# Query loads in runs of eight rows, and expert tiles that end at their last token

## What was changed

Queries are loaded so that each of the 128 partitions gets one run of 8 consecutive rows of one head (2 KB), where each took one row of every head (256 B pieces). A transpose then gives all heads for one row in eight; four such make one PSUM bank, and the copy to SBUF puts them in the order of tokens. QS holds two stacks for each of two tiles. The stacks are made further ahead, and GpSimd's split of the second tile's queries comes ahead of the first window. The tile of transposed x becomes single.

The last tile of an expert starts 128 rows ahead of its last token (or at its first row, if it has fewer than 128 tokens), so it covers some rows twice. The eight indirect clears are gone; the first 128 rows of every expert's region are cleared during attention instead. VectorE computes the new starts in its table of tiles, and the rows of the output follow.

```diff
@@ SyncE
-                sp.dma_start(heads(qraw[:, T % 2, :]),
-                             q[b, :, t * P:(t + 1) * P, :].rearrange("h p d -> p h d")).then_inc(q_in[T % 2], 16)
+                sp.dma_start(qraw[:, T % 2, :],
+                             q[b, :, t * P:(t + 1) * P, :].rearrange("h (g r) d -> h g (r d)", r=RUN)).then_inc(q_in[T % 2], 16)
+            def zero_region(e):
+                sp.dma_start(xs[e * REGION:e * REGION + P, :], x_all[:, ZERO, :]).then_inc(cleared_first, 16)
+                if 3 <= T <= 6:
+                    for e in range(2 * T - 5, min(2 * T - 3, E)):
+                        zero_region(e)
@@ GpSimd
             split_q(0)
+            split_q(1)
             windows(0, 0)
             windows(0, 1)
-            split_q(1)
...
-            for e in range(AHEAD):
-                clear_tail(e, zeroed)
-            clear_tail(AHEAD, zeroed_fourth)
-            pool.wait_ge(scattered, 16 * NT)
-            pool.wait_ge(tab_ready, 1)
+            pool.wait_ge(row_at_ready, 1)
...
+                if i == 1:
+                    pool.wait_ge(scattered, 16 * NT)
...
-            for e in range(AHEAD + 1, E):
-                clear_tail(e, zeroed)
@@ the stacks' copies (VectorE; ScalarE's likewise)
+        def qs_dst(v):
+            T, j = divmod(v, 2)
+            return QS[:, T % 2, :].rearrange("c (n r) -> c n r", r=RUN)[:, :, 4 * j:4 * j + 4]
+        def qs_src(j):
+            return bank[6 + j][:, :].rearrange("c (r n) -> c n r", r=4)
-                V.tensor_copy(pair(QS, v % 2), bank[7][:, :]).then_inc(qs_dve, 1)
+                V.tensor_copy(qs_dst(v), qs_src(1)).then_inc(qs_dve, 1)
@@ VectorE, the table of tiles
+            link(V.scalar_tensor_tensor(final, rank[0:1, 0, :], -float(P), thr[0:1, :, 0], ALU.add, ALU.max))
+            link(V.tensor_tensor(rise, final[:, 1:E], final[:, 0:E - 1], ALU.subtract))
...
-            link(V.tensor_scalar(row_of[0:1, :], start, float(P), None, ALU.mult))
+            link(V.tensor_tensor(gone, done, rise.unsqueeze(1).to_broadcast(tab), ALU.mult))
+            link(V.tensor_reduce(limit, gone, AX.X, ALU.add))
+            link(V.tensor_scalar(start, start, float(P), None, ALU.mult))
+            link(V.scalar_tensor_tensor(start, limit, final[:, 0:1], start, ALU.add, ALU.min))
+            V.tensor_copy(row_of[0:1, :], start).then_inc(row_at_ready, 1)
@@ VectorE, first tile
+                split_lo(0, 1, 1)
+                x_lo(1)
                 split_lo(0, 1, 2)
-                x_lo(1)
                 split_lo(0, 1, 3)
...
-            split_lo(0, 1, 1)
@@ TensorE
+                if p == 0:
+                    wait_qs(pe, 2 * T)
+                    wait_qs(pe, 2 * T + 1)
-                        last = T_.matmul(bank[u % 2][:, i * 2 * P:i * 2 * P + KEYS], QS[:, u // 2 % 2, 2 * (u % 2) + i, :],
+                        last = T_.matmul(bank[u % 2][:, i * 2 * P:i * 2 * P + KEYS], QS[:, r, (2 * p + i) * P:(2 * p + i + 1) * P],
...
-                if u % 4 == 3 and (u + 3) // 2 < STACKS:
-                    query_stack((u + 3) // 2)
+                if u % 4 == 0 and (u + 6) // 2 < STACKS:
+                    query_stack((u + 6) // 2)
```

More of the change, by code:

```diff
@@ L52, in moe_mlp_kernel @@
     KB = KEYS - KA
+    RUN = 8
     PAIRS = H // 2
@@ L147, in moe_mlp_kernel @@
         VB = ra.take("VB", [P, 2, H * D], F32)
-        XT_second = Region(ra.at).take("XT_second", [P, 2, DM], F32R)
-        xT = ra.take("xT", [P, 2, KC, P], F32)
+        XT_second = Region(ra.at - 2 * H * D * 4).take("XT_second", [P, 2, DM], F32R)
+        xT = ra.take("xT", [P, KC, P], F32)
+        mask = ra.take("mask", [P, VARIANTS, KEYS + NSUM], F32)
         KMX = Region(rest + 5 * DM * 4).take("KMX", [P, KG, 2, D], F32R)
@@ L168, in moe_mlp_kernel @@
         pick = ra.take("pick", [P, 2, E], F32)
-        zidx = ra.take("zidx", [P, E], U32)
         early_count = ra.take("early_count", [P, E], F32)
@@ L176, in moe_mlp_kernel @@
         iota_i = ra.take("iota_i", [P, MAXT + 1, E], F32)
-        iota_p = ra.take("iota_p", [P, E], F32)
         thr = ra.take("thr", [P, E, NT], F32)
@@ L189, in moe_mlp_kernel @@
         top_end = Region(raw_at)
-        QS = top_end.take("QS", [P, 2, 4, P], F32R)
+        QS = top_end.take("QS", [P, 2, H * P], F32R)
         PT = top_end.take("PT", [P, 2, 3 * P], F32)
@@ L193, in moe_mlp_kernel @@
         es = top_end.take("es", [P, 3, 2 * KEYS], F32)
-        mask = top_end.take("mask", [P, VARIANTS, KEYS + NSUM], F32)
         assert top_end.at <= 229312
@@ L254, in moe_mlp_kernel @@
         ident_ready, mask_ready, consts_ready, cleared = sem("ident_ready"), sem("mask_ready"), sem("consts_ready"), sem("cleared")
-        zero_set, zeroed, zeroed_fourth, zidx_ready = sem("zero_set"), sem("zeroed"), sem("zeroed_fourth"), sem("zidx_ready")
         emb_square, emb_log, emb_root, en_ready = sem("emb_square"), sem("emb_log"), sem("emb_root"), sem("en_ready")
@@ L263, in moe_mlp_kernel @@
         kws_in = [[sem(f"kws_in{r}{half}") for half in range(2)] for r in range(2)]
-        q_mm, qs_act, qs_dve = sem("q_mm"), sem("qs_act"), sem("qs_dve")
+        q_mm = [sem("q_mm_even"), sem("q_mm_odd")]
+        qs_act, qs_dve = sem("qs_act"), sem("qs_dve")
         s_mm, s_read, exp_done = sem("s_mm"), sem("s_read"), sem("exp_done")
@@ L272, in moe_mlp_kernel @@
         row_ready, sel_ready = sem("row_ready"), sem("sel_ready")
+        row_at_ready = sem("row_at_ready")
         scattered, cleared_first, x0_in = sem("scattered"), sem("cleared_first"), sem("x0_in")
@@ L385, in halves_of @@
             return 2 * ch + 2 if ch < PER else f // (UF // CHUNKS // 2) + 1
-        def pair(t, s):
-            return t[:, s].rearrange("p a n -> p (a n)")
         block = ctx.enter_context(nc.Block())
@@ L476, in _ @@
             sp.wait_ge(cleared, 1)
-            sp.dma_start(xs[0:P, :], x_all[:, ZERO, :]).then_inc(cleared_first, 16)
+            zero_region(0)
             load_v(0)
@@ L574, in split_q @@
                 if T >= 2:
-                    pool.wait_ge(q_mm, 2 * (T - 1))
+                    pool.wait_ge(q_mm[0], T - 1)
+                    pool.wait_ge(q_mm[1], T - 1)
                 G_.tensor_copy(qhl[:, r, :, 0, :], heads(qraw[:, r, :])).then_inc(pool_chain, 1)
@@ L638, in _ @@
             link(G_.iota(iota_e[:, :, :], pattern=[[-E, 2], [1, E]], base=0, channel_multiplier=0,
-                         allow_small_or_imprecise_dtypes=True))
-            link(G_.iota(iota_p[:, :], pattern=[[0, E]], base=0, channel_multiplier=1,
                          allow_small_or_imprecise_dtypes=True))
@@ L657, in scatter @@
                 if T == 0:
-                    pool.wait_ge(cleared_first, 16)
+                    pool.wait_ge(cleared_first, 16 * E)
                 if T == NT - 2:
@@ L662, in scatter @@
                                       in_=x_all[:, T, :], in_offset=None).then_inc(scattered, 16)
-            def clear_tail(e, done):
-                G_.indirect_dma_start(out=xs, out_offset=bass.IndirectOffsetOnAxis(ap=zidx[:, e:e + 1], axis=0),
-                                      in_=VA[:, 0, :], in_offset=None).then_inc(done, 16)
             for T in range(3, NT):
@@ L681, in _ @@
                 scatter(T)
-                if T == NT - 3:
-                    pool.wait_ge(pv_mm, PAIRS * (NT - 1))
-                    G_.memset(VA[:, 0, :], 0.0).then_inc(zero_set, 1)
             scatter(NT - 1)
-            pool.wait_ge(zero_set, 1)
-            pool.wait_ge(zidx_ready, 1)
-            for e in range(AHEAD):
-                clear_tail(e, zeroed)
-            clear_tail(AHEAD, zeroed_fourth)
-            pool.wait_ge(scattered, 16 * NT)
-            pool.wait_ge(tab_ready, 1)
+            pool.wait_ge(row_at_ready, 1)
             def load_x(i):
                 row = pool.value_load(row_of[0:1, i:i + 1], min_val=0, max_val=(E - 1) * REGION + N - P)
+                if i == 1:
+                    pool.wait_ge(scattered, 16 * NT)
                 if i >= AHEAD:
@@ L726, in _ @@
             for i in range(1, AHEAD):
-                pool.wait_ge(zeroed, 16 * AHEAD)
                 load_x(i)
-            for e in range(AHEAD + 1, E):
-                clear_tail(e, zeroed)
             for i in range(MAXT):
[L732 to L735, removed]
                 if i + AHEAD < MAXT - 1:
@@ L809, in query_stack @@
             def query_stack(v):
[L810 to L813, removed]
+                act.wait_ge(q_mm[0], v // 2 + 1)
+                if v >= 4:
+                    act.wait_ge(s_mm, H * (v // 2 - 1))
+                A_.copy(qs_dst(v), qs_src(0)).then_inc(qs_act, 1)
             key_halves(0)
@@ L843, in x_columns @@
                 act.wait_ge(x_mm, T + 1)
-                if T >= 2:
-                    act.wait_ge(lg_mm, T - 1)
-                A_.copy(pair(xT, T % 2), bank[x_bank(T)][:, :]).then_inc(xt_done, 1)
+                if T >= 1:
+                    act.wait_ge(lg_mm, T)
```

(46 more changed lines are left out.)

## The program it belongs to

```python
# attention: q, k, v (2, 8, 768, 64); a key window of 15 each way, and 24 block summaries
scores_l = where(|i - j| < 16, q k^T / 8, -1e9)
scores_s = q max_over_block(k)^T / 8 + log(32)
x = softmax([scores_l, scores_s]) @ [v, mean_over_block(v)]     # -> (1536, 512)
# mixture of 8 experts, each token goes to one (argmax of the normalised logits)
for e in range(8):
    mask = expert_idx == e
    out[mask] = gate_w[mask, None] * (relu(x[mask] @ w1[e]) @ w2[e])   # 512 -> 1024 -> 512
# rational MLP
h = out @ w_in                                                   # 512 -> 2048
g = (a0 + a1 h + a2 h^2 + a3 h^3) / (1 + |b0||h| + |b1| h^2 + 1e-6)
return g @ w_out                                                 # 2048 -> 512
```

## The kernel as it stood

| | before |
|---|---|
| median of three | 681.19 us (678.96 to 684.92) |
| profiled execution | 681.48 us, span 680.0 us |
| granted TensorE clock, mean | 0.987 |
| TensorE busy | 646.1 us (95%) |
| VectorE, ScalarE, GpSimd busy | 472.9, 405.7, 155.4 us |
| attention and router | to about 150 us |
| expert tiles | from 154.8 us, the clears issued from 151.8 to 167.7 us |
| query loads | 12 of 256 KB, median 5.7 us to landing |

### One profiled run, no edit

How to read it: one execution, slowest core, us unless ns; L and a number is a source line. 1 busy time by engine, 2 the same in 40 slices (tenths; PEclk the granted TensorE clock), 3 DMA queues, 4 the chain that set the end, 5 groups by cost and what they waited for, 6 DMA issues and landing times.

```text
span 680.0 us, 11274 instructions
## 1 busy us (share of the span) xinstructions
PE 646.1 (95%) x3377; PEld 540.4 (79%) x3377; DVE 472.9 (70%) x944; ACT 405.7 (60%) x762; POOL 155.4 (23%) x198
## 2 busy tenths in 40 slices
PE   5998899889989999999999999999999999999997
PEld 5688899887777777888888888888888888888885
DVE  6875566747766963143234278999988899898886
ACT  6675677716566754244244277866676666766663
POOL 3669777526000122301102002001020000110000
PEclk9998999979999999999999999999999999999999
DMA  8988798659749983275116401001010000010001
GB/s 294 250 204 198 172 223 185 207 174 344 267 139 371 342 320 105 48 258 193 63 33 218 154 16 62 1 16 32 16 62 2 15 1 1 25 39 0 1 1 62
DMA packets 57226, 86.93 MB, mean 128 GB/s; under 512 B 32632, under 2 KB 32648, under 8 KB 56016
## 3 DMA queue, kind: packets, MB, share of 16 engines
q1 hardware_dynamic: 50272, 65.96, 31.7%
q0 software_dynamic: 6448, 20.22, 9.0%
q10 hardware_dynamic: 448, 0.02, 0.0%
HBM read 63.50 MB, written 13.74 MB: 114 GB/s over the span
## 4 chain that ended last, share of the span: by engine, by line
PE 71%; DMA 11%; DVE 5%; POOL 4%; ACT 3%; issue 3%; SPq 2%; DVEq 0%; ACTq 0%; POOLq 0%
PE bank L1782 20%; PE bank L1797 19%; PE bank L1745 10%; PE bank L1724 9%; PE bank L1496 7%; DMA raw_late<-in_moe_w_dram 5%; DMA raw_early<-in_moe_w_dram 3%; DVE weights L1242 3%; DMA KWs<-KW 2%; ACT weights L881 2%; PE bank L1596 2%; PE bank L1570 2%; PE bank L1598 1%; SPq L422 1%; PE bank L1619 1%
## 5 line engine op out<-in xcount | busy, mean ns | idle before, releaser
L1782 PE MATMUL bank<-X2T,weights 128*128 128x512 f32 x576 | 143.1, 397 | 0.0
L1797 PE MATMUL bank<-weights,G 128*128 128x512 f32 x576 | 139.3, 391 | 1.8 <-DVE G L1242 1.8
L1797 PEld LDWEIGHTS bank<-weights,G 128*128 128x128 f32 x576 | 108.0, 188 | 26.4 <-DVE G L1242 2.6
L1782 PEld LDWEIGHTS bank<-X2T,weights 128*128 128x128 f32 x576 | 107.7, 188 | 24.9
L1745 PE MATMUL bank<-weights,HT 128*128 (+1 forms) x456 | 111.2, 398 | 4.1 <-DVE HT L1242 4.1
L1724 PE MATMUL bank<-weights,XT 128*128 (+1 forms) x432 | 108.7, 400 | 4.5 <-DVE weights L1242 4.0
L1745 PEld LDWEIGHTS bank<-weights,HT 128*128 128x128 f32 x456 | 84.2, 188 | 24.0 <-issue 5.0
L1724 PEld LDWEIGHTS bank<-weights,XT 128*128 128x128 f32 x432 | 79.6, 188 | 24.1 <-issue 5.4
L933 ACT ACTIVATE qd<-bank,coef 128x512 f32<-128x512 f32 x48 | 33.0, 688 | 75.8 <-PE bank L1782 75.6
L1242 DVE TENSOR_TENSOR HT<-bank,HT 128x512 fp32r<-128x512 f32 x38 | 24.5, 685 | 65.2 <-ACT HT L961 64.1
L833 ACT ACTIVATE es<-es,nmx 128x182 f32<-128x182 f32 x96 | 42.6, 444 | 32.1 <-DVE nmx L1126 31.9
(11 more groups left out here) (239 smaller groups left out, 1119.7 us busy)
## 6 DMA issues: line engine op xcount, KB each, us to landing
raw_early<-in_moe_w_dram SPq DMA_DIRECT2D x14, 1024.0 KB, 6.4
raw_late<-in_moe_w_dram SPq DMA_DIRECT2D x14, 1024.0 KB, 10.0
KWs<-KW SPq DMA_DIRECT2D x48, 182.0 KB, 4.2
y_in_order<-yo POOLq DMA_DIRECT2D x19, 256.0 KB, 3.5
xg<-x_by_slot POOLq DMA_DIRECT2D x18, 256.0 KB, 5.5
x_all<-in_moe_w_dram SPq DMA_DIRECT2D x8, 512.0 KB, 4.9
qraw<-in_q_dram SPq DMA_DIRECT2D x12, 256.0 KB, 5.7
VA<-in_v_dram SPq DMA_DIRECT2D x20, 104.0 KB
```

The lines of the kernel that those rows point to most:

```text
L1782: last = T_.matmul(bank[6 + f % 2][:, :], W[:, 0, wa, kc * F2 + f * P:kc * F2 + (f + 1) * P], X2T[c % 2][:, xa, kc * C_TOK:(kc + 1) * C_TO ...
L1797: last = T_.matmul(bank[tt][:, :], G[:, f % 2, ga, tt * P:(tt + 1) * P], W[:, 1, wa, f * DM:(f + 1) * DM], start=(f == 0 and n_ == 0), sto ...
```

## Timing with the edit

New time over old: 1.0197, so slower.

| | before | after |
|---|---|---|
| median of ten | 681.71 us (677.79 to 691.85) | 694.65 us (690.59 to 699.90) |
| ratio, 95% interval | | 1.0197 (1.0153 to 1.0242): slower, whether by 2% is open |
| profiled execution, its span | 681.48 us, 680.0 us | 693.58 us, 692.1 us |
| first expert matmul starts | 154.8 us | 167.3 us |
| from there to the end | 525.2 us | 524.8 us |

The forecast was 672.5 us (665 to 681), so the kernel moved the other way. The fourth and fifth lines of the table say where: all 12.5 us were lost before the experts begin, and nothing was won behind.

A forecast was written before the change was run, and what follows sets the result against it. It took TensorE as the bound where expert tiles follow each other, held up by others at the attention start and router's end. 681.2 - 6 (attention) - 3 (clears) + 0.5 (tile table) = 672.5 us, range 665 to 681.

The forecast's parts named there:

- With 128 pieces of 2 KB in place of 1,024 of 256 B, about 2 us less on the chain, and lighter loads relieve the crowded stretch.: Attention: fewer query-load pieces save about 2 us at the start; crowded stretch has DMA share 0.95, TensorE idle 2.9 us.
- The second query split leaves the chain and takes 1.9 us along.: Attention start: split moves ahead of the first key window into GpSimd's waiting time, taking 1.3 us and a 0.6 us cast.
- The stack copies are free.: Attention: stack copies become strided at no cost, as key columns copied so already take 682 ns against 680.
- Seven blocks of zeros, net of the query loads a gain of 2 us: Crowded attention stretch: zeros, 1.8 MB, take about 8 us over four tiles; lighter query loads still leave 2 us net gain.
- the strongest way to the other side: Attention: zero blocks delay four tiles' key swaps by 2 to 3 us each, ending at 689 us; slower by over 1%: 0.07.
- The clears that vanish are worth 3 us.: After the router and in the next expert switches: eight vanished 256 KB clears free 6.7 us of DMA, 3 us taken.
- The longer tile table takes 0.5 us.: VectorE's tile table: about seven small operations, 1.3 us, partly beside other work, take 0.5 us back.

The follow-up runs named there:

- expert part alone: Kernel before plus only the expert change: no indirect clears, seven more zero blocks stored during attention, last tile ending at its expert's last token; 685.83 us, ratio 1.0062.

## Afterwards

### Why the prediction was wrong

The kernel took 694.65 us, 12.9 us more than before (ratio 1.0197), where 672.5 us were forecast. The main cause: the new query load has the 8 heads as its outermost dimension, and it runs on 8 of the core's 16 DMA engines, as 9 semaphore updates per load instead of 16 show. With the same 128 pieces of 2 KB, but the 16 runs outermost, the whole change took 684.58 us; with each load issued as two of four heads, so that 4 engines carry it, it took 706.42 us. The attention part alone (the new query loads and the new order, without the change to the expert tiles) took 695.05 us on 8 engines and 682.25 us on 16. A rival was that the number of engines does not matter, but that the pieces of one head come in a row from HBM. It expects 694 to 700 us on 4 engines. If the twelve issues more cost their own length of 0.6 us each, it allows 702 us at most, and the fastest of the four runs took 703.32 us; how much the issues cost was not separated. The forecast gain is missing without the flaw too: on 16 engines the whole change has a ratio of 1.0032 (0.9989 to 1.0075), where the forecast is 0.987.

The forecast's terms add up to 672.7 or 672.8 us, 672.5 with rounding; this changes nothing. Point by point:

- **"With 128 pieces of 2 KB in place of 1,024 of 256 B, about 2 us less on the chain, and lighter loads relieve the crowded stretch."** This is the step that failed. It counted pieces and took it for granted that all engines carry them. In fact GpSimd's wait for queries ahead of the first expert matmul rose from 26.2 to 40.7 us. The gain was too large as well even with all engines: a 256 B piece took 22 ns on average and a 2 KB piece 121 ns (traces before and after, ahead of the experts; all pieces of these sizes, of which the queries' are under half). By that estimate an engine's share of one load was 64 x 22 = 1.4 us; it became 16 x 121 = 1.9 us on half of the engines, and would be 8 x 121 = 1.0 us on all. Eight times fewer pieces save 0.4 us per tile at best, and with the attention part alone on 16 engines no gain was clear of the noise (ratio 0.9985, 0.9943 to 1.0027).
- **How a late load becomes 12 us.** A query load took 6.7 us to landing in the mean when the whole change ran on 16 engines, and 8.0 us on 8: 16 us over twelve loads. GpSimd waited 29.9 and 40.7 us for them. On GpSimd query splits alternate with the key windows, and TensorE needs both, so its gaps in attention were 13.0 and 15.4 us (9.0 in the kernel before). Half of the price or more is the clock: at the five gaps of the kernel after it fell to 1.2 GHz, where it stood for 30.7 us ahead of the first expert matmul, and for 17.1 us both on 16 engines and in the kernel before. By gaps and half speed together 13.2 us are accounted for between before and after, against 12.5 us between the starts of the first expert matmul (154.8 and 167.3 us), and 9.2 us between 16 and 8 engines, against 8.2 us. This rests on one trace of each kernel, and why the clock fell for longer at some gaps than at others of like length was not tested; nor was it separated how much is due to the late queries and how much to other transfers that share the eight engines.
- **"The second query split leaves the chain and takes 1.9 us along."** It did not leave it: the second query load landed at 22.6 us, and the split moved ahead held the first key window, which GpSimd could begin at 24.2 us before, to 25.6 us. This too follows from the number of engines: before, that load landed at 20.5 us, so the split would have been through in time, and on 16 engines it was, by 23.0 us. Even so nothing was won there: on 16 engines the first scores began at 31.8 us, where they began at 31.0 us before, since TensorE then waited 1.2 us for a stack. With the split put back alone, on 8 engines, nothing changed that can be told (693.63 us against 694.65).
- **"The stack copies are free."** Right: 690 ns against 680 on VectorE, and a median of 568 ns against 572 on ScalarE.
- **"Seven blocks of zeros, net of the query loads a gain of 2 us", and the strongest way to the other side, zeros that delay the key swaps.** The gain did not come. The expert part alone, which stores the zeros, put the first expert matmul 5.4 us later in its trace and took 685.83 us (ratio 1.0062, 1.0029 to 1.0095), about 4 us more than the kernel before. Added to the attention part it cost 2.3 us on 16 engines (682.25 to 684.58, within the noise) and nothing on 8 (695.05 to 694.65). So the rival had the direction of the outcome and not its cause. It put 2 to 3 us on each of four tiles' key swaps; in the trace of the expert part alone the swaps, once issued, landed as soon as before (4.4 to 4.5 us in the mean in both). That it is the zeros that cost the 4 us fits the place and was not tested alone.
- **"The clears that vanish are worth 3 us."** Nothing shows of them. From the first expert matmul to the end it was 525.2 us before, 524.8 us after, 525.3 us with the expert part alone. The waits ahead of expert matmuls shrank from 8.6 to 6.8 us, but the longest grew from 1.68 to 2.27 us, the clock fell to 1.2 GHz for 3.4 us as it ended, and the busy time of the first of the two expert matmuls grew from 108.7 to 110.2 us.
- **"The longer tile table takes 0.5 us."** Not separated, and nothing shows of it: it runs partly ahead of and partly beside the first expert matmuls, and from the start of the last matmuls of the router to the first expert matmul it was 7.4 us before and 7.0 us after.

The Trainium skill's rule ("DMA: Bandwidth & Descriptors", "Why a DMA increments its semaphore by 16 and not by 1") that the slowest dimension of both sides sets the number of engines would have told it from the diff alone. The trace agrees in all four cases: 16 updates per DMA with 128 or 16 outermost, 9 with 8, 5 with 4.

### What to carry to other kernels

Before pieces are counted, look at the outermost dimension of both sides of a DMA: here a size of 8 instead of 16 cost 10 us in twelve loads of 256 KB, and 13 us in the kernel with the attention part alone; swapping two dimensions gave it back. The larger factor outermost cost nothing here, since the copy behind it could undo the order. Take a load's weight as time on an engine, pieces per engine times the time of one, not as a number of pieces; in a trace, a lower DMA share together with longer waits for DMA is a sign that only a part of the engines work (from 57 to 105 us, with the attention part alone, the share was 0.84 on 16 engines and 0.75 on 8, while GpSimd waited 28.0 and 40.7 us for queries ahead of the experts). And where a wait makes TensorE idle, look at its clock: here half of the price or more stood there.

### What the runs showed of the hardware

- The number of engines can be read from the semaphore: 16, 9 and 5 updates per DMA for outermost sizes of 128 or 16, 8, and 4. With a size of 8 the first update came 1.1 us after the issue and the second never before 3.8 us.
- A piece of 2 KB took 121 ns and one of 256 B 22 ns on average ahead of the experts (medians 84 and 18 ns): eight times the bytes for 5.5 times the time. In this kernel longer runs gained nothing that could be measured.
- TensorE waited longer for key swaps, which use 16 engines, when the query loads used 4 (15.1 us, against 7.3 us on 8 and 6.7 us on 16). The swaps themselves took 5.2, 5.1 and 4.6 us to landing in the mean, the first one 7.1, 5.8 and 3.8 us; the rest of the wait goes with swaps that were issued later.
- Short gaps of TensorE can cost twice. Four gaps of 2.8 to 4.3 us in the kernel after each went with 6.8 us at 1.2 GHz, and gaps of 2.9 and 1.9 us in the kernel before with 3.4 us each. Not every gap does: with the second split put back, one of 2.3 us among the expert tiles went without.
